# The last stage's pairs of passes written out on TensorE, and the transform stage with other buffers, loads and work order

**Profile.** One profiled execution on the slowest core, in us unless ns is written; L12 is line 12 of the kernel. 1 busy time (PEld: TensorE's weight loads), 2 busy tenths in 40 slices (PEclk: granted clock), 3 DMA queues, 4 the chain that ended last, 5 costly groups with the idle time before them and its releaser, 6 DMA issues.

```text
span 973.0 us, 14699 instructions
## 1 busy us (share of the span) xinstructions
PE 951.3 (98%) x4182; PEld 781.0 (80%) x4182; DVE 749.8 (77%) x1156; ACT 597.2 (61%) x1074; POOL 651.7 (67%) x524
## 2 busy tenths in 40 slices
PE   8899999999999999999999999999999989999998
PEld 6687788888888888878788888888888868888886
DVE  6869988888888888999666766766676757767665
ACT  5554545555455455454677767777777756776765
POOL 3116878978888888788476666756756665675452
PEclk9999999999999999999999999999999989999999
DMA  9922011021211210302800100110020011001001
GB/s 376 327 49 81 1 54 55 34 102 43 81 42 43 81 67 18 134 22 79 309 1 0 64 22 1 43 43 1 1 85 1 1 45 44 0 1 43 1 1 43
DMA packets 24123, 59.32 MB, mean 61 GB/s; under 512 B 7802, under 2 KB 14594, under 8 KB 23298
## 3 DMA queue, kind: packets, MB, share of 16 engines
q1 hardware_dynamic: 22484, 51.10, 14.7%
q0 software_dynamic: 1584, 7.55, 2.1%
HBM read 38.40 MB, written 20.24 MB: 60 GB/s over the span
## 4 chain that ended last, share of the span: by engine, by line
PE 54%; DVE 1%; issue 1%; ACT 1%; DVEq 0%; ACTq 0%
PE bank L1178 23%; PE bank L1196 9%; PE bank L1198 9%; PE bank L1197 9%; PE bank L1119 2%; PE bank L1154 1%; PE bank L1153 1%; PE bank L1152 1%; DVE gv L931 0%; DVE rem L923 0%; ACT sn L653 0%; ACT rnd L646 0%; ACT gh L661 0%; DVE val L866 0%; DVE xr L839 0%
## 5 line engine op out<-in xcount | busy, mean ns | idle before, releaser
L417 POOL TENSOR_TENSOR gl<-gv,gh 128x502 fp32r<-128x502 f32 x189 | 242.1, 1292 | 190.3 <-ACT gh L661 190.3
L399 POOL TENSOR_TENSOR al<-act_,ah 128x502 fp32r<-128x502 f32 x144 | 191.4, 1350 | 8.3 <-ACT ah L570 8.2
L931 DVE TENSOR_TENSOR gv<-sn,bank 128x502 f32<-128x502 f32 x192 | 129.8, 676 | 56.8 <-ACT sn L653 55.0
L661 ACT ACTIVATE gh<-gv 128x502 fp32r<-128x502 f32 x192 | 118.7, 618 | 84.0 <-DVE gv L931 83.8
L923 DVE SCALAR_TENSOR_TENSOR rem<-rnd,bank 128x502 f32<-128x502 int32 x192 | 125.4, 674 | 55.2 <-ACT rnd L646 54.9
L394 POOL TENSOR_TENSOR act_<-gate,val 128x502 f32<-128x502 f32 x72 | 113.5, 1576 | 65.5 <-DVE val L866 60.4
L570 ACT ACTIVATE ah<-act_ 128x502 fp32r<-128x502 f32 x144 | 89.5, 627 | 103.6 <-PE bank L1154 47.0
L653 ACT ACTIVATE sn<-rem 128x502 f32<-128x502 f32 x192 | 119.2, 621 | 53.4 <-DVE rem L923 53.3
L1196 PE MATMUL bank<-gh,wo 128*128 128x502 f32 x384 | 150.7, 393 | 1.1 <-DVE gl L935 1.0
L1198 PE MATMUL bank<-gh,wo 128*128 128x502 f32 x384 | 150.2, 391 | 0.0
L1197 PE MATMUL bank<-gl,wo 128*128 128x502 f32 x384 | 150.0, 391 | 0.0
(11 more groups left out here) (144 smaller groups left out, 1752.1 us busy)
## 6 DMA issues: line engine op xcount, KB each, us to landing
xin<-xq SPq DMA_DIRECT2D x6, 1032.0 KB, 8.0
x_d<-xr SPq DMA_DIRECT2D x6, 1004.0 KB, 3.8
xr<-x_d SPq DMA_DIRECT2D x6, 1004.0 KB, 5.0
out<-yo SPq DMA_DIRECT2D x10, 502.0 KB, 2.8
tev<-tev_d POOLq DMA_DIRECT2D x6, 756.0 KB, 8.2
wo_d<-wot SPq DMA_DIRECT2D x8, 512.0 KB, 2.6
wo<-wo_d SPq DMA_DIRECT2D x8, 512.0 KB, 6.5
w_d<-w2t SPq DMA_DIRECT2D x4, 896.0 KB, 4.6
```

The source lines that it names most:

```text
L399: nc.gpsimd.tensor_tensor(al[:, f % 2, s, :], act_[:, s, :], ah[:, f % 2, s, :].bitcast(F32), ALU.subtract).then_inc(a_lo, 1)
L417: nc.gpsimd.tensor_tensor(gl[:, e, :], gv[:, e, :], gh[:, e, :].bitcast(F32), ALU.subtract).then_inc(g_lo, 1)
L931: nc.vector.tensor_tensor(gv[:, e, :], sn[:, e % 2, :], bank_of(q, (C11, C12, C22, CHAIN)[e]), ALU.mult).then_inc(gvs, 1)
```

**Starting point.**

- median of 3 runs: 975.72 us (975.32 to 976.21)
- the profiled execution: 974.8 us; its span, first to last instruction, 973.0 us
- TensorE busy: 951.3 us (98%), 4182 matmuls recorded
- VectorE, GpSimd, ScalarE busy: 749.8 us (77%), 651.7 us (67%), 597.2 us (61%)
- mean granted TensorE clock: 0.994 of full

**Computes.**

```
X = np.fft.fft(x, axis=1); X = np.fft.fft(X, axis=2); x = X.real      # x: 2 x 3008 x 256
x = x.reshape(6016, 256)
gate = 1 / (1 + np.exp(-(x @ w_gate)));  val = x @ w_val               # 256 -> 1536
x = (gate * val) @ w_out                                               # 1536 -> 256
h = x @ w_in;  g = h * np.cos(h);  out = g @ w_out2                    # 256 -> 2048 -> 256
```

**Change tried.** Three things change. In the last stage TensorE's hardware loop over pairs of passes is gone: p = 1 to 5 are written out. In the transform stage, `wh1` and `wl1` move into unused columns of `qh` and `ql` (`HOLE`), the table tev's second half is no longer under them and waits only for the fourth weight split and for x tile 4; x tile 2 is issued ahead of weight piece 5, and x tile 5 behind the second table's middle tile; the first quarter of `wo` has a buffer of its own (`stage0`) and is loaded and split in the transform stage; ScalarE does `turned_hi(5)` ahead of `odd_x_hi(3)`; TensorE does `odd_tile(3)` and two parts of batch 1 ahead of the second table's first use. In chunk 0 the other three quarters of `wo` are split at f = 1, 4, 7, the low parts of batch 1's odd rows at f = 3, 5, 8, 10 one at a time, and half of `combine(1)` goes ahead of the chunk.

```diff
-    wh = [ph[:, HOLE:HOLE + WC], put("wh1", WB + 2 * WC, [WC], F32R)[:, :]]
-    wl = [pl[:, HOLE:HOLE + WC], put("wl1", WB + 3 * WC, [WC], F32R)[:, :]]
+    wh = [ph[:, HOLE:HOLE + WC], qh[:, HOLE:HOLE + WC]]
+    wl = [pl[:, HOLE:HOLE + WC], ql[:, HOLE:HOLE + WC]]
...
-    stage = put("stage", R + 4128, [2, WC])
+    stage, stage0 = put("stage", R + 4128, [2, WC]), put("stage0", R + 30720, [T1 // NO * D])
...
@@ SyncE
         load_w(4)
+        load_x(2)
         load_w(5)
-        for i in range(2, XT):
-            load_x(i)
+        load_x(3)
+        load_x(4)
+        sp.wait_ge(w_done, 2 * WCH)
+        load_o1(0)
+        sp.wait_ge(ev_in[M + 1], 16)
+        load_x(5)
...
@@ GpSimd
-        for i, t in enumerate((qh, ql)):
-            nc.gpsimd.memset(t[96:P, :].bitcast(F32), 0.0).then_inc(blank, 1)
+        for i, (t, cols) in enumerate(((qh, slice(0, HOLE)), (ql, slice(0, HOLE)), (qh, slice(HOLE + WC, PAIRS)), (ql, slice(HOLE + WC, PAIRS)))):
+            nc.gpsimd.memset(t[96:P, cols].bitcast(F32), 0.0).then_inc(blank, 1)
...
             if i == M:
-                pool.wait_ge(w_done, 2 * WCH)
+                pool.wait_ge(w_lo, 4)
+                pool.wait_ge(x_in[0], 48)
...
+        pool.wait_ge(w_done, 2 * WCH)
+        for i, t in enumerate((qh, ql)):
+            nc.gpsimd.memset(t[96:P, HOLE:HOLE + WC].bitcast(F32), 0.0).then_inc(blank, 1)
...
@@ ScalarE
         turned_lo(4)
+        turned_hi(5)
         odd_x_hi(3)
-        turned_hi(5)
...
         odd_hi(0)
+        act.wait_ge(e_done, 4)
+        act.wait_ge(nyq_x_cp, 1)
+        out1_hi(0)
         odd_x_hi(5)
         even_x_hi(5)
-        for n in range(4):
+        for n in range(3):
             even_hi(1, n)
+        copy_h(1, (0,))
+        even_hi(1, 3)
         for n in range(4):
             even_lo(1, n)
-        copy_h(1)
+        copy_h(1, (1,))
...
@@ VectorE
         fold_quarter(5)
-        odd_rest(0)
+        out1_lo(0)
         even_x_lo(5)
         odd_x_lo(5)
+        odd_rest(0, range(4))
         dve.wait_ge(wn_in, 32)
         nc.vector.tensor_tensor(wn[:, :], wnh[:, :], wnl[:, :], ALU.add).then_inc(wn_sum, 1)
+        combine(1, (0,))
...
-            if first and f % (T1 // NO) == 0:
...
+            if first and f in (1, 4, 7):
+                out1_lo(f // 3 + 1)
+            if first and f in (3, 5, 8, 10):
+                odd_rest(1, ((3, 5, 8, 10).index(f),))
             if first and f == 0:
-                combine(1)
+                combine(1, (1,))
...
@@ TensorE
-                    pe.wait_ge(e_lo, 4)
+                    pe.wait_ge(e_lo, k + 1)
...
         even_rest(0, 0)
+        even_rest(0, 1)
+        odd_tile(3).then_inc(odd_used, 1)
+        even_part(1, 2, (0,))
+        even_part(1, 0, (0,))
         even_part(0, 2, every)
-        even_rest(0, 1)
         even_part(0, 3, every)
         even_rest(0, 2)
-        odd_tile(3).then_inc(odd_used, 1)
         even_rest(0, 3)
-        for n in range(4):
-            even_part(1, n, (0,))
+        even_part(1, 3, (0,))
+        even_part(1, 1, (0,))
         odd_tile(4).then_inc(odd_used, 1)
...
-        for q in range(QN):
-            quad(1, q, 1, False, q == 0)
-        with pe.Fori(1, PCH // 2) as k:
-            for s in (0, 1):
-                for q in range(QN):
-                    quad(2 * k + s, q, s, False)
+        for p in range(1, PCH):
+            for q in range(QN):
+                quad(p, q, p % 2, False, p == 1 and q == 0)
```

More of the change, by code:

```diff
@@ L136, in build @@
     o1 = lambda t, i: t[:, i * (T1 // NO):(i + 1) * (T1 // NO), :]
-    stage1 = lambda i: stage[:, i % 2, 0:T1 // NO * D].rearrange("p (t n) -> p t n", n=D)
+    stage1 = lambda i: (stage[:, i % 2, 0:T1 // NO * D] if i else stage0[:, :]).rearrange("p (t n) -> p t n", n=D)
     U = banks[0:4]
@@ L162, in build @@
     wn_out, wn_in, wn_sum = sem("wn_out"), sem("wn_in"), sem("wn_sum")
-    o1_in, o1_hi, o1_lo = [sem("o1_in0"), sem("o1_in1")], sem("o1_hi"), sem("o1_lo")
+    o1_in, o1_hi, o1_lo = [sem(f"o1_in{i}") for i in range(NO)], sem("o1_hi"), sem("o1_lo")
     bg, ag, bv, av = sem("bg"), sem("ag"), sem("bv"), sem("av")
@@ L232, in _ @@
         sp.wait_ge(xo_lo, XT)
-        for i in range(2):
-            sp.dma_start(stage1(i), o1(wo1.rearrange("(t p) n -> p t n", p=P), i)).then_inc(o1_in[i], 16)
+        for i in (1, 2):
+            load_o1(i)
         store_odd(1)
@@ L242, in _ @@
             load_nyq(b, 1, FU[1] + FU[2], nyq_all)
-        for i in range(2, NO):
-            sp.wait_ge(o1_lo, i - 1)
-            sp.dma_start(stage1(i), o1(wo1.rearrange("(t p) n -> p t n", p=P), i)).then_inc(o1_in[i % 2], 16)
+        sp.wait_ge(o1_lo, 2)
+        load_o1(3)
         def load_w2(c, k):
@@ L486, in even_x_hi, with copy_h @@
             nc.scalar.activation(xe[:, i // M, 0, i % M, :, :], ff[:, :, :], ACT.Copy).then_inc(xe_hi, 1)
-        def copy_h(b):
-            for q in range(2):
+        def copy_h(b, qs=(0, 1)):
+            for q in qs:
                 act.wait_ge(odd_h, 2 * b + q + 1)
@@ L548, in _ @@
         even_lo(0, 0)
-        even_hi(0, 2)
         even_lo(0, 1)
@@ L552, in _ @@
         even_x_hi(4)
+        even_hi(0, 2)
         even_hi(0, 3)
@@ L598, in tile_b @@
                 nc.scalar.activation(scrap[32:33, 0:1], wn[32:33, 0:1], ACT.Sin, scale=0.0)
-            if first and f % (T1 // NO) == 0:
-                i = f // (T1 // NO)
-                act.wait_ge(o1_in[i % 2], 16 * (i // 2 + 1))
-                nc.scalar.activation(wo[:, i, 0, :, :], stage1(i), ACT.Copy, scale=SCALE1).then_inc(o1_hi, 1)
+            if first and f in (0, 3, 6):
+                out1_hi(f // 3 + 1)
             if not first and not last:
@@ L762, in even_x_lo, with combine @@
             nc.vector.tensor_tensor(xe[:, i // M, 1, i % M, :, :], ff[:, :, :], xe[:, i // M, 0, i % M, :, :].bitcast(F32), ALU.subtract).then_inc(xe_lo, 1)
-        def combine(b):
-            for q in range(2):
+        def combine(b, qs=(0, 1)):
+            for q in qs:
                 dve.wait_ge(odd_x, 2 * b + q + 1)
@@ L773, in combine, with odd_rest @@
                     nc.vector.tensor_tensor(fbuf[:, q, i, :], X_OF[q][:, 0:ODD], fbuf[:, q, 0, :], op).then_inc(f_out, 1)
-        def odd_rest(b, qs=(0, 1)):
-            for q in qs:
+        def odd_rest(b, parts):
+            for part in parts:
+                q, (i, u) = part // 2, ((1, 0), (2, 3))[part % 2]
                 hi, lo = ((ph, pl), (qh, ql))[q]
[L778 to L781, removed]
+                dve.wait_ge(o_hi, 4 * b + 2 * q + i)
+                dve.wait_ge(w_lo, WCH)
+                nc.vector.tensor_tensor(lo[rows(q), col(b, u)], fbuf[rows(q), q, i, :], hi[rows(q), col(b, u)].bitcast(F32), ALU.subtract).then_inc(o_lo, 1)
         nc.vector.memset(zero[:, :].bitcast(F32), 0.0).then_inc(zeros, 1)
@@ L826, in _, with out1_lo @@
         fold_quarter(5)
-        odd_rest(0)
+        def out1_lo(i):
+            dve.wait_ge(o1_hi, i + 1)
+            nc.vector.scalar_tensor_tensor(wo[:, i, 1, :, :], stage1(i), SCALE1, wo[:, i, 0, :, :].bitcast(F32), ALU.mult, ALU.subtract).then_inc(o1_lo, 1)
+        out1_lo(0)
         even_x_lo(5)
         odd_x_lo(5)
+        odd_rest(0, range(4))
         dve.wait_ge(wn_in, 32)
         nc.vector.tensor_tensor(wn[:, :], wnh[:, :], wnl[:, :], ALU.add).then_inc(wn_sum, 1)
+        combine(1, (0,))
         def evac_b(c):
@@ L866, in tile_b @@
                     nc.vector.tensor_tensor(pair[:, s, :], even[:, n, :], O[:, 0:NC], op).then_inc(pairs, 1)
-            if first and f in (4, 5):
-                odd_rest(1, (f - 4,))
             dve.wait_ge(sig, 2 * g + 1)
@@ L1098, in _ @@
         even_rest(0, 0)
+        even_rest(0, 1)
+        odd_tile(3).then_inc(odd_used, 1)
+        even_part(1, 2, (0,))
+        even_part(1, 0, (0,))
         even_part(0, 2, every)
-        even_rest(0, 1)
         even_part(0, 3, every)
         even_rest(0, 2)
-        odd_tile(3).then_inc(odd_used, 1)
         even_rest(0, 3)
-        for n in range(4):
-            even_part(1, n, (0,))
+        even_part(1, 3, (0,))
+        even_part(1, 1, (0,))
         odd_tile(4).then_inc(odd_used, 1)
[L1108 to L1111, removed]
+        for m in (1, 2):
+            for n in range(4):
+                even_part(1, n, (m,))
         odd_tile(5)
```

18 lines of the change are left out of this document (11 added, 7 removed).

**After the run.** Faster: a run takes 1.4% less time than it did.

The changed kernel takes 961.99 us (median of 4 runs, 961.74 to 962.36) against 975.52 us for the kernel before in the same comparison: a ratio of 0.9864, 95% interval 0.9847 to 0.9881. Forecast were 964.8 us.

The account below looks back on a forecast made before the run. TensorE, busy 98% of the span, bounds the kernel, so only its waits can be won. Loop 6.5, transform stage 3.8 and chunk 0 0.6 sum to 10.9 us: 975.7 to 964.8 us, range 961.7 to 967.7.

Parts of the forecast that it names:

- The loop: Last stage, entry to p = 4: writing out the loop removes the jump back's code refetch and low clock, 6.5 us.
- Both halves of the price: Last stage at p = 4: 4.34 us for the jump's stall and another 2.2 us for the low clock after it.
- the stall stays: Rival, last stage: the stall is not the jump's fetch, or written-out code stalls too at p = 4; 971.3 us, chance 0.06.
- The second table and `turned_hi(5)`: Transform stage: table waits go (2.4 us), the low clock with them (1.7 us); `turned_hi(5)` run earlier gains 1.3 us.
- The new waits: Transform stage: the new order adds TensorE waits of 0.6, 0.5 and 1.1 us, 2.2 us together.
- the rests: Transform stage: new TensorE waits at `even_rest(0, 1)`, 0.6 us, and `even_rest(0, 3)`, 0.5 us.
- the landing of x tile 5 counts only from 46.4 us on, and then one for one: Transform stage: landing by 46.4 us hides TensorE's 1.1 us wait for `xe`; the forecast took 47.5 us.
- Chunk 0: Chunk 0: the 1.1 us wait at f = 2 goes, some wait appears at f = 3; gain 0.6 us.
- The wait that I expected at f = 3: Chunk 0: the second quarter's split at f = 1 makes TensorE wait 0.3 to 0.8 us at f = 3.
- Only the loop gives: Rival, transform stage: late loads or a returning low clock leave its length as before; 969.2 us, chance 0.12.
- slower: Rival, last stage: code fetches stall written-out passes, up to 4.3 us each; slower from three pieces on, chance 0.03.
- the new waits are hidden: Rival, transform stage: x tile 5 lands by 46.4 us; 963.7 us, counted within the forecast's chance of 0.79.

Follow-up runs that it names:

- x5: The changed kernel with x tile 5 issued right behind x tile 4, ahead of the first quarter of `wo`: 963.7 us.
- x7: The kernel before with only ScalarE's `turned_hi(5)` put ahead of `odd_x_hi(3)`: 974.6 us in one run.
- x6: The changed kernel with x tile 5 issued at the landing of the second table's first tile, the first quarter of `wo` behind it: 959.91 us.
- x9: The kernel of x6 with the split of the second quarter of `wo` behind tile f = 2 of chunk 0 instead of f = 1: 961.83 us.
- x1: The changed kernel with TensorE's hardware loop over pairs of passes put back in the last stage: 969.44 us.
- x10: The changed kernel with `odd_rest(1)` as before, two parts ahead of the product at f = 4 and two at f = 5: 962.58 us in one run.

**Why the prediction was right.**

- **The loop (forecast 6.5 us, measured 6.5).** Place, cause and size held: put back it costs 7.0 us of span, alone it gains 6.5, an entry without a jump costs nothing. Both halves of the price were needed; the list of waits shows only 4.2. The rival "the stall stays" is out. The Trainium skill, on the page that this rival rested on ("Runtime: NRT & Kernel Launch", section "Instruction fetch mechanics"), gives TensorE room for 128 KB of code. The trace does not bear that out as room for a loop: by q8's pace a round of 720 matmuls is some 6 pieces of 16 KB, an estimate of 96 KB, and its jump back stalled, while the one of 576 matmuls did not.
- **The second table and `turned_hi(5)` (forecast 2.4 + 1.7 and 1.3 us).** In the profiled execution the table landed at 44.6, as forecast, without a wait. That was luck in part: in six other executions of the same loads it landed 0.3 to 1.1 us after TensorE was ready for it. The clock stayed at 1.00 there too. x5 shows that x tile 5's place does it and not TensorE's new order alone, and x7 that `turned_hi(5)` needs it. `turn_rest(5)` came 2.1 us earlier (35.12 against 37.26), forecast 1.3: the whole wait went, and the work ahead of it was already 0.4 us early.
- **The new waits (forecast 2.2 us).** Listed are 0.8 us in front of the rests (forecast 1.1), and 1.28 and 0.92 us behind x tile 5 (forecast one of 1.1). That is 3.0 us and not 2.2. Several sizes were off and mostly cancel: the load took 6.5 us from its issue at 42.44, so that VectorE began at 48.95, 1.4 us late; the new `out1_lo(0)` took 0.95 us and not 2.0, which I had taken from chunk 0, where GpSimd works. I also did not say that `odd_tile(4)` stands on TensorE's queue behind the folding of tile 5, because VectorE does `odd_x_lo(4)` only after it. Net 3.5 us for the stage, forecast 3.8: the gains came to some 6.5 us and the new waits to 3.0, where 6.0 and 2.2 were forecast, so that the net figure is this close is in part luck. What held well is the form: "the landing of x tile 5 counts only from 46.4 us on, and then one for one". In x6 VectorE takes the tile up at 46.00 and TensorE waits for neither `xol` nor `xe`; in the changed kernel and in x9 (47.27) chunk 0 follows it at 12.6 us, which puts the turning point at 46.2 (58.87 - 12.62 = 46.25).
- **Chunk 0 (forecast 0.6 us, measured 2.5).** This is the term that was mis-sized. The prediction gave the rest of the chunk nothing, as "the same work on VectorE in other places", but one quarter of `wo` (2.0 us) and half of `combine(1)` (0.9 us) had left the chunk. The wait that I expected at f = 3 came (6.27 instead of 5.45 us). What I missed is in the kernel before: 0.4, 0.8 and 0.7 us lost in tiles f = 6 to 8, of which the list of waits shows two pieces of 0.2 us; no single piece put back brings them back. I had priced the chunk by that list instead of by VectorE's work. The experiments find 1.1 us of the 2.5 in single pieces; the rest is not shown.
- **The rivals.** None came true. "Only the loop gives" would have left the transform stage as long as before; "slower" needed stalls in written-out code, and there is no wait on issue in it; "the new waits are hidden" did not come either, in this kernel (x6 does it). The result lies below the forecast mostly because of chunk 0, a gain that none of them held, and it lies in the range with 0.3 us to spare (961.99 against 961.7).

**What to carry over.**

In these runs a jump back of TensorE's loop cost nothing with a body of 288 or 576 matmuls, and 6.5 to 7.0 us with one of 720, the low clock behind it included. Where a wait on issue stands at a jump back, try the loop written out or with a shorter body. A transfer that is moved behind another has a place that is best: x tile 5 was too early in one place and too late in the other, and the middle one gained 2 us. Where two engines are both nearly full, price a change by the work that it takes from or gives to the other engine and by the length of a tile, not by the listed waits. Don't carry an operation's duration from a stage where GpSimd works to one where it is idle.

**What the runs showed of the hardware.**

- TensorE's wait on issue came with a body of 720 matmuls (stall 4.18 us before, 4.49 us in x1 and 4.2 us in x7) and not with one of 288 or 576.
- A matmul of 502 columns is recorded with 0.39 us, while the next begins after 0.23. A gap of up to 0.16 us between two counts as busy, and small gaps are not listed: tile f = 7 of the kernel before lost 0.8 us, in front of and inside its last two groups of three, of which the list shows one wait of 0.2 us.
- Behind two or three waits of 1.1 to 1.6 us close together the granted clock was 0.5 for 3.4 us (the kernel before, x5, x7); behind 1.3 us and, five us later, 0.9 us it stayed at 1.00 (the changed kernel). With the stall of over 4 us the stretch at half clock was longer: in the kernel before it began while TensorE still stood, and every window of half a microsecond from 794.0 to 800.5 shows 0.50.
- VectorE's four parts of `odd_rest(1)` took 0.54, 0.54, 1.63 and 1.63 us in the changed kernel, spread, and 1.00 us for each pair of them in x10; `out1_lo` took 0.95 or 2.03 us. In the changed kernel's chunk 0 the long ones all ran beside a GpSimd operation of 1.58 to 1.61 us, the short ones beside one of 2.06 to 2.47 us.
